# A fused gated-scan, GLU and routed-expert kernel: q/k/v loads and one store moved behind a pass's products, and another order of the lead-in

## The chip, the cores and the metric

The kernel runs on one core of a Trainium2 chip. The metric is the device time of one launch in microseconds (us). The times before are 1213.28, 1205.08 and 1212.21 us, median 1212.21 us.

## The reference

Three stages, all float32, sizes fixed:

```python
# 1. gated complex scan: B=4 batches, H=8 heads, S=768 steps, D=48
mag = sqrt(a_re**2 + a_im**2); scale = minimum(mag, 0.999) / (mag + 1e-6)
for t in range(S):
    S_re, S_im = a_re_n*S_re - a_im_n*S_im + k_t (outer) v_t, a_re_n*S_im + a_im_n*S_re
    y[t] = q_t . S_re
# 2. per token (3072 tokens of 384): RMS norm, then a gated layer with 1536 columns
x = (silu(xn @ w_gate) * (xn @ w_val)) @ w_out
# 3. top-1 routing over 8 experts (cosine logits / tau), then per expert
out[mask] = gate * (relu(x[mask] @ w1[e]) @ w2[e])
```

## The kernel before, in words

The scan is worked in chunks of 128 time steps, two chunks (u = 0 and 1) to a **pass**. A batch has 3 passes, so there are 12 passes, `NP = 12`, i = 0 to 11. A pass i holds, interleaved by a table written out by hand (`STEPS`, `ZERO_STEPS`, `ONE_STEPS`, ...): the scan's own steps ("lev") of pass i, the preparation ("pre", "sq") of pass i+1's decays, the gated layer ("glu", "finA") of pass i-1 and the tail of pass i-2 ("fin": last output chunk, routing logits). Each engine walks through the same table and issues its own part of each step in that order; semaphores alone tie the engines together. Two things come first: the **lead-in**, `SQUARES` and `FIRST_STEPS` (bodies -2 and -1), which turns the first two chunks' decays into magnitude, reciprocal, phase, sine and cosine before the first product can start.

The steps that matter here:

- "output" 0 to 3 (L1130, L1133) and "products" 0, 1 (L1145) on TensorE (PE): very many small products, 32 columns of weights by 48. They stand at a pass's end. A chunk that opens a batch has no state part (L1133), one that closes a batch has no "products". Only in the middle pass of a batch (i = 1, 4, 7, 10) do both chunks have both.
- "out" (L1184) and "gate" (L1168 to L1170) on PE: wide products of the gated layer, 384 or 256 columns.
- "sums" (L642 to L647 on VectorE (DVE), L509 to L514 on GpSimd (POOL)), "recip" (L652), "quotients" (L539, L543, POOL), "tangent", "double" (L926, L930, ScalarE (ACT)), "angle" (L665, DVE), "phase" (L1066, L1070 on PE, L671 to L679 on DVE), "sines" (L936 to L939, ACT), "own" (L526, L529 POOL; L659 DVE), "rotate" (in the lead-in L622, DVE), "signs" (L609, L611), "clear" (L614): the preparation's chain.

The loads of decays, q, k and v are issued by the SP queue (`decays`, `queries_and_keys`, `values`, all through L399), each 192 KB in rows of 192 bytes. Inside the loop of L450 they stand as decays(i+1), queries_and_keys(i+1), values(i), each held back only by the semaphore of its own buffer: q and k by `kcs_ready` (the rotation of that chunk is done, so q_t and k_t are free), v by `y_ready` and `kv_ready`. The gated layer's result of a chunk (x2) goes to DRAM by two stores a pass, both issued by ACT (L977): that of chunk 0 after finA's "out" 5, in the midst of "output" and "products", that of chunk 1 after "out" 11.

After the passes come a drain and then, in a second block (L1302 on), the experts in units of 480 rows, none of which this change touches.

Of the kernel before, what the change touches and what calls it, by code (L numbers as in the profile page):

```python
# [33 lines left out]
P = 128  # L34
# [5 lines left out]
U = 2  # L40
# [41 lines left out]
def going_on(n):  # L82

    return n - n // NC
# [8 lines left out]
def turned_by(i):  # L93
# [44 lines left out]
FIRST_STEPS = [("pre", step, u) for step, u in (  # L138
    ("roots", 0), ("roots", 1), ("masks", 0), ("signs", 0), ("sums", 0), ("signs", 1), ("sums", 1), ("recip", 0), ("recip", 1), ("clear", 0),
    ("quotients", 0), ("quotients", 1), ("tangent", 0), ("double", 0), ("angle", 0), ("phase", 0), ("tangent", 1), ("double", 1), ("angle", 1),  # L140
    ("own", 0), ("phase", 1), ("sines", 0), ("rotate", 0), ("own", 1), ("clear", 1), ("sines", 1), ("rotate", 1))]
ZERO_STEPS = [
# [70 lines left out]
def build(nc, q, k, v, a_re, a_im, w_gate, w_val, w_out, rms_g, emb, tau, w1, w2, out, xd):  # L213
# [11 lines left out]
    with top:  # L225
# [57 lines left out]
        with a:  # L283
# [68 lines left out]

            names = ("wo_loaded a_cleared masks_ready scales_ready whi_ready wdiff_ready wlo_ready xhi_ready small_loaded sq_ready m2_ready turns_ready mag_ready a1_ready den_ready rm_ready "
                     "signed_ready dd_ready rd_ready ima_ready rmd_ready t_ready r_ready rr_ready absre_ready at_ready th_ready "
# [38 lines left out]
            with nc.Block() as block:  # L393

                @block.sync
                def _(sp):
# [22 lines left out]
                    def values(i):  # L419
                        for u in range(U):  # L420

                            sp.wait_ge(sm["y_ready"], i * U + u + 1)
                            sp.wait_ge(sm["kv_ready"], going_on(max(i * U + u - 1, 0)) + CREDIT)
                            load(i, u, v_t, v, v_loaded)

                    def third(n):
# [4 lines left out]
                        sp.dma_start(landing[n % 3], (w_gate, w_val)[n % 2][:, at:at + THIRD].rearrange("(k p) f -> p k f", p=P)).then_inc(staged[n % 3], 16)  # L431

                    decays(0)
                    queries_and_keys(0)
# [15 lines left out]
                    for i in range(2, NP):  # L450
                        if 2 < i < NP - 1:
                            decays(i + 1)
                        if i < NP - 1:
                            queries_and_keys(i + 1)
                        values(i)

                    sp.wait_ge(sm["y_ready"], NU + CREDIT)
# [6 lines left out]
                def _(pool):  # L464
# [13 lines left out]

                    for t, val in ((ident, 0.0), (upto, 1.0), (last, 0.0), (halfpi, float(np.float32(np.pi / 2)))):
                        done(g.memset(t[:, :], val))  # L480
# [18 lines left out]
                    def body(i, stages):  # L499
                        np_ = (i + 1) * U  # L500
                        n0 = i * U
                        for stage, step, x in steps_of(i):
                            if stage not in stages:
                                continue
                            if step == "sums":
                                u = x
                                pool.wait_ge(sm["a1_ready"], np_ + u + 1)
                                pool.wait_ge(sm["den_ready"], np_ + u + 1)
                                g.tensor_tensor(dd[u][:, :, :], a1[u][:, :, :], den[u][:, :, :], ALU.mult).then_inc(sm["dd_ready"], 1)  # L509
                                pool.wait_ge(sm["signed_ready"], np_ + u + 1)  # L510
# [50 lines left out]
                def _(dve):  # L561
                    w = nc.vector

                    dve.wait_ge(sm["small_loaded"], 48)
                    link_n = 0
# [6 lines left out]

                    link(w.tensor_tensor(embs[:, :], emb_sb[:, :], emb_sb[:, :], ALU.mult))
                    link(w.tensor_reduce(embn[:, 0:1], embs[:, :], AX.X, ALU.add))
                    dve.wait_ge(consts, n_first)
# [16 lines left out]
                    def body(i, stages):  # L592
# [4 lines left out]
                        for stage, step, x in steps_of(i):  # L597
# [30 lines left out]
                            elif step == "names":  # L628
                                link_n = 3
                                dve.wait_ge(sm["emb_ready"], link_n)  # L630
                                link(w.tensor_scalar(embn[:, 2:3], embn[:, 1:2], 1e-6, None, ALU.add))
# [5 lines left out]
                            elif step == "sums":  # L637
# [7 lines left out]
                                for u in (x,):  # L645
                                    dve.wait_ge(sm["den_ready"], np_ + u + 1)
                                    w.scalar_tensor_tensor(out=rm[u][:, :, :], in0=mag[u][:, :, :], scalar=0.999, in1=mag[u][:, :, :],  # L647
                                                           op0=ALU.min, op1=ALU.mult).then_inc(sm["rm_ready"], 1)
# [175 lines left out]
                def _(act):  # L824
                    s = nc.scalar
                    act.dma_start(emb_sb[:, :], emb).then_inc(sm["small_loaded"], 16)
                    act.dma_start(gcol[:, :], rms_g.rearrange("(k p) -> p k", p=P), allow_slow_non_contiguous=True).then_inc(sm["small_loaded"], 16)
                    act.dma_start(tau_sb[:, :], tau.to_broadcast([P, 1])).then_inc(sm["small_loaded"], 16)
                    act.wait_ge(consts, n_first)

# [14 lines left out]
                    def body(i, stages):  # L845
                        np_, n0 = (i + 1) * U, i * U
                        m, e = i - 1, i - 2
                        for stage, step, x in steps_of(i):
# [20 lines left out]
                            elif step == "abs":  # L869
                                u = x  # L870
                                act.wait_ge(sm["m2_ready"], np_ + (U if stage == "sq" else 0) + u + 1)
                                s.activation(absre[u][:, :, :], re_t[u][:, :, :], ACT.Abs).then_inc(sm["absre_ready"], 1)
                            elif step == "masks":
                                act.wait_ge(sm["emb_ready"], 2)
                                s.activation(embn[:, 1:2], embn[:, 0:1], ACT.Sqrt).then_inc(sm["emb_ready"], 1)
# [95 lines left out]
                            elif step == "out" and x % OUT_PARTS == OUT_PARTS - 1:  # L971
# [4 lines left out]
                                act.wait_ge(sm["x2_ready"], chunk + 1 + ONE)  # L976
                                act.dma_start(xd[bass.ds(chunk * P, P), 0:HD], x2[s_][:, :]).then_inc(x2_stored[s_], 16)  # L977
                            elif step == "square":
# [686 lines left out]
```

## Time and profile before

| | us |
|---|---|
| runs | 1213.28, 1205.08, 1212.21 |
| median | 1212.21 |
| the profiled execution's own time | 1210.51 |
| its span, first to last instruction | 1208.2 |
| PE busy | 1124.7 (93%) |
| VectorE, ScalarE, GpSimd busy | 804.7, 625.7, 349.8 |
| mean granted clock of TensorE | 0.979 |

In the page's 40 slices of 30.2 us, passes 0 and 1 lie in slices 2 to 6, passes 2 to 11 in slices 6 to 29, and the experts in slices 31 to 40. A row of the timeline is: start, length, engine, line, operation, what is written and read, how many, and in brackets how long the engine stood idle before it and for whom. "<-issue" means that the engine waited for nothing that the profile shows.

### The profile page before, as it was taken

The numbers are of one execution on the slowest core, as the hardware profiler recorded it, in microseconds if no ns is written. First come the engines' busy times: TensorE is split into PE (matmuls) and PEld (weight loads), VectorE is DVE, ScalarE is ACT, GpSimd is POOL, SyncE is SP. The second block draws the span as 40 slices with busy tenths as digits, with TensorE's granted clock in tenths as the row PEclk, the third lists the DMA queues.
The fourth block names the chain that finished last, engine by engine and source line by source line (L and its number), as shares of the span: only waits on it lengthen the run. The fifth ranks groups of instructions, "written<-read, shape, count | busy, mean of one in ns | idle before, by whom it ended". The sixth has DMA issues, their size and how long they took to land. (4 is left out here: it accounts for less than half of the span.)

```text
span 1208.2 us, 45398 instructions
## 1 busy us (share of the span) xinstructions
PE 1124.7 (93%) x19443; PEld 976.5 (81%) x19443; DVE 804.7 (67%) x1615; ACT 625.7 (52%) x1388; POOL 349.8 (29%) x338
## 2 busy tenths in 40 slices
PE   1767899999999999999999999999998999999996
PEld 0446779788796979888797979788877999999996
DVE  5795968787775878787787777636276455545553
ACT  4857375564746465574647375543434334433442
POOL 7140433340605133331506042300002222232222
PEclk9988999999999999999999999999998999999999
DMA  8222421030302121030303020000305633344411
GB/s 170 63 71 43 106 48 36 4 80 3 81 4 56 28 44 40 19 65 3 81 4 76 9 48 10 16 15 4 119 9 186 210 114 107 126 144 137 141 40 32
DMA packets 157138, 78.30 MB, mean 65 GB/s; under 512 B 131029, under 2 KB 144866, under 8 KB 156960
## 3 DMA queue, kind: packets, MB, share of 16 engines
q1 hardware_dynamic: 148560, 59.04, 19.3%
q0 software_dynamic: 4384, 11.88, 3.6%
q10 hardware_dynamic: 4016, 4.73, 1.2%
q8 instruction: 145, 2.38, 0.8%
q14 instruction: 33, 0.27, 0.1%
HBM read 66.15 MB, written 10.67 MB: 64 GB/s over the span
## 5 line engine op out<-in xcount | busy, mean ns | idle before, releaser
L1184 PE MATMUL pO<-wo_sb,hid 128*128 128x384 f32 x576 | 208.8, 502 | 0.2 <-ACT x L975 0.2
L970 ACT ACTIVATE silu<-pGV 128x256 f32<-128x256 f32 x144 | 55.1, 383 | 206.6 <-PE pGV L1170 205.9
L1184 PEld LDWEIGHTS pO<-wo_sb,hid 128*128 128x128 f32 x576 | 104.0, 193 | 57.2 <-issue 2.9
L1168 PE MATMUL pGV<-xT_hi,wg_hi 128*128 128x256 f32 x432 | 134.2, 311 | 1.2 <-issue 1.2
L1518 ACT ACTIVATE h_hi<-pH 128x240 fp32r<-128x240 f32 x128 | 47.5, 371 | 158.8 <-PE pH L1463 158.8
L751 DVE TENSOR_TENSOR hid<-silu,pGV 128x256 f32<-128x256 f32 x144 | 59.3, 414 | 101.2 <-ACT silu L970 100.8
L526 POOL TENSOR_TENSOR qcs<-qin,kin 128x384 f32<-128x384 f32 x24 | 24.9, 1036 | 351.4 <-issue 329.5
L1169 PE MATMUL pGV<-xT_lo,wg_hi 128*128 128x256 f32 x432 | 121.9, 282 | 1.6 <-issue 1.6
L1170 PE MATMUL pGV<-xT_hi,wg_lo 128*128 128x256 f32 x432 | 121.8, 282 | 0.0
L1169 PE MATMUL pGV<-xT_lo,wv_hi 128*128 128x256 f32 x432 | 121.5, 281 | 0.0
L1168 PE MATMUL pGV<-xT_hi,wv_hi 128*128 128x256 f32 x432 | 121.5, 281 | 0.0
L1170 PE MATMUL pGV<-xT_hi,wv_lo 128*128 128x256 f32 x432 | 121.2, 281 | 0.0
L702 DVE TENSOR_TENSOR KT<-KT,PP 96x512 f32<-96x512 f32 x144 | 105.1, 730 | 0.0
L1632 DVE SCALAR_TENSOR_TENSOR h_lo<-pH,h_hi 128x240 fp32r<-128x240 f32 x128 | 52.2, 407 | 79.5 <-ACT h_hi L1518 79.5
L700 DVE TENSOR_TENSOR QT<-QT,PP 96x512 f32<-96x512 f32 x144 | 100.7, 699 | 4.4 <-PE pL L1094 4.0
L1169 PEld LDWEIGHTS pGV<-xT_lo,wg_hi 128*128 128x128 f32 x432 | 82.1, 190 | 5.1 <-issue 2.4
L1168 PEld LDWEIGHTS pGV<-xT_hi,wg_hi 128*128 128x128 f32 x432 | 81.9, 190 | 5.2 <-DVE xT_lo L743 0.8
L1170 PEld LDWEIGHTS pGV<-xT_hi,wg_lo 128*128 128x128 f32 x432 | 81.9, 190 | 0.4 <-issue 0.4
L1168 PEld LDWEIGHTS pGV<-xT_hi,wv_hi 128*128 128x128 f32 x432 | 81.6, 189 | 0.0
L1170 PEld LDWEIGHTS pGV<-xT_hi,wv_lo 128*128 128x128 f32 x432 | 81.6, 189 | 0.0
L1169 PEld LDWEIGHTS pGV<-xT_lo,wv_hi 128*128 128x128 f32 x432 | 81.5, 189 | 0.0
L1341 POOL DMA_INDIRECT out_dram<-yb,index_out x32 | 33.0, 1031 | 129.6 <-DVE yb L1627 97.4
(306 smaller groups left out, 3123.9 us busy)
## 6 DMA issues: line engine op xcount, KB each, us to landing
raw<-in_moe_w SPq DMA_DIRECT2D x20, 768.0 KB, 8.3
w_sb<-in_moe_w SPq DMA_DIRECT2D x16, 768.0 KB, 7.7
re<-in_a_re SPq DMA_DIRECT2D x24, 192.0 KB, 3.1
im<-in_a_im SPq DMA_DIRECT2D x24, 192.0 KB, 3.6
qin<-in_q SPq DMA_DIRECT2D x24, 192.0 KB, 3.0
kin<-in_k SPq DMA_DIRECT2D x24, 192.0 KB, 3.9
vin<-in_v SPq DMA_DIRECT2D x24, 192.0 KB, 4.0
routed_rows<-x ACTq DMA_DIRECT2D x24, 192.0 KB, 2.4
```

What stands on the lines that cost most here:

```text
L526: g.tensor_tensor(qk[u][:, :, :], q_t[u][:, :, :], k_t[u][:, :, :], ALU.mult).then_inc(sm["qk_ready"], 1)
L700: w.tensor_tensor(qr, qr, pv[:, :, 0:1].to_broadcast([D2, H * nb, L]), ALU.mult).then_inc(q_level[u], 1)
L702: w.tensor_tensor(kl, kl, pv[:, :, 1:2].to_broadcast([D2, H * nb, L]), ALU.mult).then_inc(k_level[u], 1)
L751: w.tensor_tensor(hid[:, f, :], act_g[f % 2], pGV[f % 2][:, TOKS:2 * TOKS], ALU.mult).then_inc(sm["h_ready"], 1)
L970: s.activation(act_g[f % 2], pGV[f % 2][:, 0:TOKS], ACT.Silu).then_inc(sm["act_ready"], 1)
L1168: mm.matmul(to, hi, x_hi[:, kk, :], start=(kk == 0), stop=False)
L1169: mm.matmul(to, hi, x_lo[:, kk, :], start=False, stop=False)
L1170: ins = mm.matmul(to, lo, x_hi[:, kk, :], start=False, stop=(kk == KC - 1))
L1184: ins = mm.matmul(pO[:, 0:HD], hid[:, f, s_ * P:(s_ + 1) * P], wo_sb[:, f, :], start=(f == 0), stop=(f == NF - 1))
L1341: g.indirect_dma_start(out, bass.IndirectOffsetOnAxis(ap=index_out[u][0:RB, s_:s_ + 1].bitcast(U32), axis=0), yb[u][0:RB, s_, :], None, bo ...
L1518: s.activation(h_hi[:, f, :], pH[f % 3][:, 0:ROWS], ACT.Relu).then_inc(sm["h_hi_ready"], 1)
L1632: w.scalar_tensor_tensor(out=h_lo[:, f, :], in0=pH[f % 3][:, 0:ROWS], scalar=0.0, in1=h_hi[:, f, :].bitcast(F32), op0=ALU.max, op1=ALU.sub ...
```

## The change

Two parts. In the passes: the SP queue now waits, in each round of the loop (i = 2 to 11), until all output and products of pass i-1 are done, then issues the store of x2's chunk 0 of pass i-2's gated result (which ACT no longer issues, except in the drain), then q and k of pass i+1 and v of pass i. In the lead-in: ACT loads its square-root table on a small operation of its own, before the decays have landed; the sum of squares of the expert names moves from DVE to an ACT operation in "masks"; the product `dd` of the first two chunks moves from POOL to DVE; the steps of the first chunk stand ahead of the second's, and the two "clear" steps come last.

```diff
 FIRST_STEPS = [("pre", step, u) for step, u in (
-    ("roots", 0), ("roots", 1), ("masks", 0), ("signs", 0), ("sums", 0), ("signs", 1), ("sums", 1), ("recip", 0), ("recip", 1), ("clear", 0),
...
+    ("roots", 0), ("roots", 1), ("masks", 0), ("signs", 0), ("sums", 0), ("recip", 0), ("quotients", 0), ("signs", 1), ("sums", 1),
...
+                    def store(m):
+
+                        sp.wait_ge(sm["x2_ready"], m * U + 1 + ONE)
+                        sp.dma_start(xd[m * U * P:(m * U + 1) * P, 0:HD], x2[0][:, :]).then_inc(x2_stored[0], 16)
...
                     for i in range(2, NP):
                         if 2 < i < NP - 1:
                             decays(i + 1)
+
+                        sp.wait_ge(sm["y_ready"], i * U + U)
+                        sp.wait_ge(sm["kv_ready"], going_on(i * U + U - 2) + CREDIT)
+                        store(i - 2)
                         if i < NP - 1:
                             queries_and_keys(i + 1)
                         values(i)
+                    store(NP - 2)
...
-                    for t, val in ((ident, 0.0), (upto, 1.0), (last, 0.0), (halfpi, float(np.float32(np.pi / 2)))):
+                    for t, val in ((halfpi, float(np.float32(np.pi / 2))), (ident, 0.0), (upto, 1.0), (last, 0.0)):
...
-                                g.tensor_tensor(dd[u][:, :, :], a1[u][:, :, :], den[u][:, :, :], ALU.mult).then_inc(sm["dd_ready"], 1)
+                                if i >= 0:
+                                    g.tensor_tensor(dd[u][:, :, :], a1[u][:, :, :], den[u][:, :, :], ALU.mult).then_inc(sm["dd_ready"], 1)
...
-                    link(w.tensor_tensor(embs[:, :], emb_sb[:, :], emb_sb[:, :], ALU.mult))
-                    link(w.tensor_reduce(embn[:, 0:1], embs[:, :], AX.X, ALU.add))
...
+                                    if i < 0:
+                                        dve.wait_ge(sm["a1_ready"], np_ + u + 1)
+                                        w.tensor_tensor(dd[u][:, :, :], a1[u][:, :, :], den[u][:, :, :], ALU.mult).then_inc(sm["dd_ready"], 1)
...
+                    act.wait_ge(consts, 1)
+                    s.activation(rms[:, 0:1], halfpi[:, :], ACT.Sqrt).then_inc(sm["root_resident"], 1)
+                    act.wait_ge(sm["root_resident"], 1)
...
+                                act.wait_ge(sm["small_loaded"], 48)
+                                s.activation(embs[:, :], emb_sb[:, :], ACT.Square, accum_out=embn[:, 0:1]).then_inc(sm["emb_ready"], 2)
...
-                                act.dma_start(xd[bass.ds(chunk * P, P), 0:HD], x2[s_][:, :]).then_inc(x2_stored[s_], 16)
+                                if x >= OUT_FIRST or i == NP:
+                                    act.dma_start(xd[bass.ds(chunk * P, P), 0:HD], x2[s_][:, :]).then_inc(x2_stored[s_], 16)
```

**The SP queue, one round of the loop.** Before, with the semaphores that each transfer waits for:

```order
L399 DMA im<-in_a_im 128x8x48
L399 DMA qin<-in_q 128x8x48 [waits kcs_ready]
L399 DMA kin<-in_k 128x8x48
L399 DMA qin<-in_q 128x8x48 [waits kcs_ready]
L399 DMA kin<-in_k 128x8x48
L399 DMA vin<-in_v 128x8x48 [waits kv_ready,y_ready] x2
```

And in the changed kernel:

```order
L399 DMA im<-in_a_im 128x8x48
L436 DMA routed_rows<-x 128x384 [waits x2_ready,kv_ready,y_ready]
L399 DMA qin<-in_q 128x8x48 [waits kcs_ready]
L399 DMA kin<-in_k 128x8x48
L399 DMA qin<-in_q 128x8x48 [waits kcs_ready]
L399 DMA kin<-in_k 128x8x48
L399 DMA vin<-in_v 128x8x48 [waits kv_ready,y_ready] x2
```

The store stands at the head of the group, and the queue being in order, all six loads behind it wait for the pass's products too.

**DVE, the lead-in.** Before, from the first chunk's "sums" to its phase (scratch is dd, then its reciprocal, then the angle; raw is the cleared buffer):

```order
L642 TENSOR_SCALAR sqre<-mag 128x384
L643 SCALAR_TENSOR_TENSOR rr<-scratch,mag 128x8x48
L647 SCALAR_TENSOR_TENSOR mag<-mag 128x384
L609 TENSOR_SCALAR half<-re 128x384
L611 SCALAR_TENSOR_TENSOR im<-half,im 128x384
L642 TENSOR_SCALAR sqre<-mag 128x384
L643 SCALAR_TENSOR_TENSOR rr<-scratch,mag 128x8x48
L647 SCALAR_TENSOR_TENSOR mag<-mag 128x384
L652 RECIPROCAL scratch<-scratch 128x384 x2
L614 MEMSET raw 128x1024
L665 SCALAR_TENSOR_TENSOR scratch<-sqre,half 128x384
```

And in the changed kernel:

```order
L651 TENSOR_SCALAR sqre<-mag 128x384
L652 SCALAR_TENSOR_TENSOR rr<-scratch,mag 128x8x48
L658 TENSOR_TENSOR scratch<-sqre,rr 128x384
L659 SCALAR_TENSOR_TENSOR mag<-mag 128x384
L664 RECIPROCAL scratch<-scratch 128x384
L617 TENSOR_SCALAR half<-re 128x384
L619 SCALAR_TENSOR_TENSOR im<-half,im 128x384
L651 TENSOR_SCALAR sqre<-mag 128x384
L652 SCALAR_TENSOR_TENSOR rr<-scratch,mag 128x8x48
L658 TENSOR_TENSOR scratch<-sqre,rr 128x384
L659 SCALAR_TENSOR_TENSOR mag<-mag 128x384
L677 SCALAR_TENSOR_TENSOR scratch<-sqre,half 128x384
```

The first reciprocal stands right behind the first chunk's sums, the second one behind the first chunk's angle, and the memset is gone from here to the end of the lead-in.

**ACT, the head of the lead-in.** Before:

```order
L867 ACT_TABLE_LOAD
L867 ACTIVATE sqre<-re 128x384
L868 ACTIVATE scratch<-im 128x384
L867 ACTIVATE sqre<-re 128x384
L868 ACTIVATE scratch<-im 128x384
L872 ACTIVATE scratch<-re 128x384 x2
L891 ACT_TABLE_LOAD
L891 ACTIVATE mag<-sqre 128x384 x2
```

And in the changed kernel:

```order
L842 ACT_TABLE_LOAD
L842 ACTIVATE rms<-halfpi 128x1
L882 ACTIVATE sqre<-re 128x384
L883 ACTIVATE scratch<-im 128x384
L882 ACTIVATE sqre<-re 128x384
L883 ACTIVATE scratch<-im 128x384
L887 ACTIVATE scratch<-re 128x384 x2
L908 ACTIVATE mag<-sqre 128x384 x2
L890 ACTIVATE hid,embn<-hid 8x384
```

One table load is left of two, and it stands ahead of the operation that waits for the decays.

## Rows read from the trace of the kernel before

**Rows 1.** The page: busy us (share) xinstructions; slices of 30.2 us; instruction queue.
```profile
PE 1124.7 (93%) x19443; PEld 976.5 (81%) x19443; DVE 804.7 (67%) x1615; ACT 625.7 (52%) x1388; POOL 349.8 (29%) x338
...
PE   1767899999999999999999999999998999999996
...
q8 instruction: 145, 2.38, 0.8%
```

**Rows 2.** Waits of PE, 150 to 900 us: total us, times, longest.
```profile
PE pG L1145 <- issue: 3.8, 3, 1.8
PE pM L1130 <- issue: 2.9, 4, 2.3
```

**Rows 3.** Timeline of PE at the end of pass 7.
```profile
575.24 0.62 PE L1145 MATMUL pL<-vin,raw 128*32 128x48 f32 x29 [0.39 <-issue]
...
582.34 0.20 PE L1130 MATMUL pM<-vin,raw 128*32 128x48 f32 x1 [2.29 <-issue]
```

**Rows 4.** Windows: us, PE busy (xmatmuls), PEclk, DMA share, GB/s.
```profile
571.63:575.24 3.61, 3.22 (x145) 1.00 0.02 5
575.25:582.33 7.08, 4.68 (x124) 1.00 0.45 99
582.34:591.58 9.24, 9.24 (x125) 1.00 0.41 78
375.46:379.26 3.80, 1.84 (x142) 1.00 0.58 137
...
781.28:785.05 3.77, 1.89 (x144) 1.00 0.17 57
445.75:456.65 10.90, 10.67 (x143) 1.00 0.67 128
...
380.08:383.49 3.41, 3.41 (x6) 0.50 0.90 168
786.30:789.70 3.40, 3.40 (x7) 0.50 0.30 58
```

**Rows 5.** Timeline of the SP queue, the same end of pass 7.
```profile
576.46 0.37 SPq L399 DMA_DIRECT2D qin<-in_q  x1
```

**Rows 6.** DMA queues, 575.3 to 579.6 us: packets, MB, share of 16 engines.
```profile
q1 hardware_dynamic: 2067, 0.39, 47.1%
```

**Rows 7.** DMA queues, 579.6 to 580.95 us.
```profile
q8 instruction: 1, 0.02, 5.9%
```

**Rows 8.** Timeline, the lead-in: ACT.
```profile
5.58 1.28 ACT L867 ACT_TABLE_LOAD   x1 [5.58 <-DMA im<-in_a_im]
...
9.80 1.28 ACT L891 ACT_TABLE_LOAD   x1
...
11.09 0.94 ACT L891 ACTIVATE mag<-sqre 128x384 f32<-128x384 f32 x2
```

**Rows 9.** Timeline, the lead-in: SP, DVE and POOL.
```profile
2.88 0.71 SPq L399 DMA_DIRECT2D im<-in_a_im  x1
...
11.64 0.36 DVE L642 TENSOR_SCALAR sqre<-mag 128x384 f32<-128x384 f32 x1 [1.41 <-ACT mag L891]
...
12.98 1.15 DVE L609 TENSOR_SCALAR half<-re 128x384 bf16<-128x384 f32 x1
...
14.17 1.30 DVE L611 SCALAR_TENSOR_TENSOR im<-half,im 128x384 f32<-128x384 bf16 x1
...
17.51 4.96 DVE L652 RECIPROCAL scratch<-scratch 128x384 f32<-128x384 f32 x2
...
20.49 0.99 POOL L539 TENSOR_TENSOR sqre<-scratch,sqre 128x384 f32<-128x384 f32 x1
...
22.63 0.91 DVE L614 MEMSET raw<- 128x1024 f32 x1 [0.16 <-issue]
...
26.89 1.30 DVE L665 SCALAR_TENSOR_TENSOR scratch<-sqre,half 128x384 f32<-128x384 f32 x1
```

**Rows 10.** DMA, time to landing of im's loads, 0 to 45 us.
```profile
DMA to landing us min/median/max: 3.3/4.0/4.6
```

More of the change, by code:

```diff
@@ L138 @@
 FIRST_STEPS = [("pre", step, u) for step, u in (
-    ("roots", 0), ("roots", 1), ("masks", 0), ("signs", 0), ("sums", 0), ("signs", 1), ("sums", 1), ("recip", 0), ("recip", 1), ("clear", 0),
-    ("quotients", 0), ("quotients", 1), ("tangent", 0), ("double", 0), ("angle", 0), ("phase", 0), ("tangent", 1), ("double", 1), ("angle", 1),
-    ("own", 0), ("phase", 1), ("sines", 0), ("rotate", 0), ("own", 1), ("clear", 1), ("sines", 1), ("rotate", 1))]
+    ("roots", 0), ("roots", 1), ("masks", 0), ("signs", 0), ("sums", 0), ("recip", 0), ("quotients", 0), ("signs", 1), ("sums", 1),
+    ("tangent", 0), ("double", 0), ("angle", 0), ("recip", 1), ("phase", 0), ("own", 0), ("quotients", 1), ("tangent", 1), ("sines", 0), ("double", 1),
+    ("angle", 1), ("own", 1), ("phase", 1), ("rotate", 0), ("sines", 1), ("rotate", 1), ("clear", 0), ("clear", 1))]
 ZERO_STEPS = [
@@ L351, in build @@
             totals = pM[:, EARLY * NE:2 * EARLY * NE]
-            names = ("wo_loaded a_cleared masks_ready scales_ready whi_ready wdiff_ready wlo_ready xhi_ready small_loaded sq_ready m2_ready turns_ready mag_ready a1_ready den_ready rm_ready "
+            names = ("wo_loaded root_resident a_cleared masks_ready scales_ready whi_ready wdiff_ready wlo_ready xhi_ready small_loaded sq_ready m2_ready turns_ready mag_ready a1_ready den_ready rm_ready "
                      "signed_ready dd_ready rd_ready ima_ready rmd_ready t_ready r_ready rr_ready absre_ready at_ready th_ready "
@@ L562, in _ @@
                     w = nc.vector
-                    dve.wait_ge(sm["small_loaded"], 48)
                     link_n = 0
@@ L629, in body @@
                                 link_n = 3
+                                dve.wait_ge(sm["small_loaded"], 48)
                                 dve.wait_ge(sm["emb_ready"], link_n)
```

## The prediction

> **What bounds the kernel now.** I read the page first, then PE's waits, then the timeline at the places that they named, then the DMA queues of single microseconds. The page shows one engine at the bound: PE is busy 93% of the span, and its row of slices stands at 9 from slice 7 to slice 28, where the other three engines have room [rows 1]. So in passes 2 to 11 an edit gains only what PE stands idle, or what its clock loses. PE's waits from 150 to 900 us are short and nearly all of one kind, "issue": the largest are 3.8 us in 3 waits before the products and 2.9 us in 4 before the output [rows 2]. No semaphore of another engine stands behind them. The longest, 2.29 us, is in the end of pass 7 [rows 3].
>
> What PE waits for there is its own code. The page has a DMA queue "instruction" with 145 packets and 2.38 MB [rows 1], 16.4 KB each; 19,443 products, each with its weight load, over 145 packets make 134 products a packet. I take such a packet for one block of PE's instructions, about 128 products. Rows of the windows bear it out: from the end of one such wait to the start or end of the next lie 124 to 145 products (those that reach over a window's rim are counted in it) [rows 4]. The small products of the output run through a block in about 2 us: a block that stands in them must have its successor at hand within that time.
>
> In a quiet case the successor takes 3.6 us from the start of the block before it (571.63 to 575.24, DMA share 0.02, ending in the 0.39 us wait) [rows 3, 4]. In the end of pass 4 and of pass 10 it takes 3.80 and 3.77 us, and in that of pass 7 it takes 7.08 us [rows 4]. There SP issues q and k of chunk 0 at 576.46 [rows 5]; until 579.6 queue q1 moves 2,067 packets and the instruction queue none [rows 6]; the instruction packet comes right after, at 579.6 to 580.95 [rows 7], and PE goes on at 582.34. The code is fetched behind the loads of q and k.
>
> **The loads and the store.** They now wait for the pass's output and products. No byte and no instruction of PE is added or taken. What this gives: in pass 7 the fetch should take the quiet 3.6 us instead of 7.08, shorter than the 4.8 us from 575.24 to where PE stood (582.34 less 2.29 is 580.05), so the whole 2.29 us wait goes [rows 3, 4]. In passes 4 and 10 the fetch gets from 3.8 to 3.6 us, 0.2 us each; about 1.6 us of wait stays in each, as the block itself is too short. Sum 2.7 us. Bounds: nothing, if the fetch was late for another reason, and 6.7 us, if all waits of these two lines go [rows 2].
>
> The clock is a second item. After the ends of passes 4 and 10, and not after that of pass 7, the granted clock is at 1.2 instead of 2.4 GHz for 3.4 us each (0.50 in the windows from 380.08 and 786.30), with PE busy throughout [rows 4]: 1.7 us lost each time. Since the waits that stood just ahead of them get hardly shorter, I count no gain; the bound is 3.4 us.
>
> What is queued behind the new waits: q and k of pass i+1, v of pass i and the next round's decays. All are wanted most of a pass later: q and k by "own", v by the output, the decays by the squares at its end. The store loses at most the few microseconds to the pass's end, and ACT asks for it only in the "logits" step, late in the next pass. ACT is rid of one DMA issue per pass, which is worth nothing with PE at the bound. The seven transfers now start together after the products, 7 x 0.19 MB. In rows 6 0.39 MB kept the 16 engines busy for 47.1% of 4.3 us, so 1.34 MB make 6.9 us of full DMA (an estimate). There PE runs wide products: the block at pass 5's end lasts 10.90 us [rows 4], more than 6.9 + 3.6 for the next fetch; that at pass 7's end lasts 9.24 us, but begins in the output (the second row of rows 3 is one), so its successor is asked for ahead of the burst. Hidden, at a price of 0; without that cover see the slower rival.
>
> **The lead-in.** It stands alone at the head of the span, so its chain counts one for one as far as the next chain takes it over. Before, the chain is: ACT's squares behind a table load of 1.28 us, a second load of 1.28 us, magnitude at 11.09 [rows 8]; DVE's sums at 11.64, both reciprocals from 17.51, second angle ending at 28.19 [rows 9]. Now, step by step:
> - ACT: the second chunk's decays, issued at 2.88 [rows 9], land after up to 4.6 us [rows 10], at 7.5. From the start of the first squares (5.58 + 1.28) to the magnitude are 4.2 us, of which 1.28 are the second load [rows 8]. Of the sum 2.56 us of loads, the wait for that landing eats about 1: magnitude at 9.6, 1.5 us earlier.
> - DVE: its sums still start 0.55 us later, at 10.1. They take 1.34 (11.64 to 12.98) plus dd, which is now DVE's: 0.56, like its other products of this size; beside POOL 1.30, as its signs [rows 9]. First reciprocal at 12.0 instead of 17.51, done (4.96 / 2) at 14.5.
> - POOL: two products of 0.99, until 16.5. DVE meanwhile does the second chunk's signs, and at the same time as POOL these take 1.15 and 1.30 [rows 9]: until 17.0. Sums with dd 1.9, until 18.9; the first angle 0.5 to 1.3; the second reciprocal 2.5, until 21.9 to 22.7.
> - POOL's two products 2.0, until 23.9 to 24.7; the second angle 0.56, or 1.30 as before [rows 9]: it ends at 24.4 to 26.0, against 28.19.
>
> A gain of 2.2 to 3.8 us. I take 2.3, near the low end, since each DVE operation with a POOL product beside it is long in the rows. The two memsets (0.91 each [rows 9]) leave the chain between the chunks and stand after the rotations; I cost them at 0, because ACT still copies transposed tiles for PE then. If that cover is gone they cost 1.8, which leaves 0.5: bounds 0.5 and 3.8.
>
> **The sum.** 1210.51 (the profiled execution's own time) - 2.7 - 2.3 = 1205.5. The median of the runs is 1.7 above that execution, so I forecast 1207.2, rounded 1207.
>
> **The rivals.**
> - The loads are innocent: the late fetch in pass 7 is chance, or the fetch is late in any case. For it: passes 4 and 10 wait as well, and 10 has a DMA share of only 0.17 [rows 4]. Against it: the order of packets in rows 6 and 7. Then only the lead-in is left: 1212.2 - 2.3 = 1210.
> - The Trainium skill ("Runtime: NRT & Kernel Launch", "Instruction fetch mechanics") says that code comes in 16 KiB blocks of 256 instructions through a DMA queue of the engine's own, mostly hidden; the block size agrees with rows 1, the hiding does not with rows 3, and by it the sum would be the first rival's. The same skill ("DMA: Bandwidth & Descriptors", "Queues, rings and completion order") says that a DMA engine takes turns between its queues packet by packet, by which a fetch would lose only a turn to the loads, and the sum would again be the first rival's. The packets of rows 6 and 7 don't look like turns.
> - The lead-in's gain is taken over: pass 0 has its own waits for code and for weights, and PE's slices 2 to 4 stand at 7, 6 and 7 [rows 1]. Then only the 2.7: 1209.5.
> - Slower: the burst after the products holds back the code of the next block. It decides from the point at which burst and fetch (6.9 + 3.6 = 10.5 by the estimate) pass the 9.24 and 10.90 us of the blocks named above; if the burst lasted 12 us and no fetch got ahead of it, pass 7's would stall 12 + 3.6 - 9.24 = 6.4 and pass 5's 4.7 us, each with a clock fall of 1.7: 14.5 lost, 5 gained, so 1212.2 + 9.5 = 1221.7. For it: one queue now holds it all. Against it: there is traffic in both blocks before as well (DMA share 0.41 and 0.67), and PE is busy 9.24 of 9.24 and 10.67 of 10.90 us [rows 4].
> - Both parts give more: the clock falls go too (3.4), and the lead-in gives 3.8: 1207.2 - 3.4 - 1.5 = 1202.3.
> - That the change doesn't do what it says can be excluded for the loads by the order of SP's queue, not for the chain.
>
> **How the numbers follow.** The forecast (both parts, no clock) 0.48; innocent loads 0.17; lead-in taken over 0.14; slower 0.05; more 0.16. The range for 8 in 10: from 1202, the last case, to 1212, the two middle ones with 2 us of the spread that the three runs show; the slower case and some of the runs' own scatter (1205 to 1213) stay out. One per cent is 12 us, about what a measurement can tell from no change: faster than 1200 would take the last case and luck of 2 us, 0.07; slower than 1224 the burst and more, 0.02; within 1% 0.91.
>
> **What would show it.** In the changed kernel's trace: no q1 packets in the output and products; the wait in pass 7 gone, those of passes 4 and 10 at 1.2 to 1.7 us; ACT's magnitude near 9.6, DVE's first reciprocal near 12.0, its second angle ending between 24.4 and 26. Wrong would be: waits at the same places at the same lengths with quiet queues (the first rival), new "issue" waits within 15 us of a pass's end (the slower one), or the end of pass 0 at the old time in spite of an early angle.

## The result, and the profile after

| us | before | changed |
|---|---|---|
| median of the runs beside each other (20 each) | 1208.72 | 1202.64 |
| lowest, highest | 1203.85, 1213.28 | 1198.89, 1206.56 |
| the profiled execution's own time | 1210.51 | 1202.25 |
| its span | 1208.2 | 1200.5 |

The ratio is 0.9944, 95% interval [0.9928, 0.9959]. The medians lie 6.1 us apart and the ratio makes 6.8 us, half a per cent, which 20 runs on each side do tell from nothing. The median of before is 3.5 us below the median of the three runs that the prediction started from. So the forecast of 1207 missed the time by 4.4 us, of which 3.5 are the base; the forecast of the difference was -5.0 (1212.2 to 1207.2) against -6.1. Against the base as it came out, 1207 would have been a gain of 1.7 us.

The page of the changed kernel, the rows that answer to [rows 1], and its queues (packets, MB, share of 16 engines):

```profile
PE 1121.5 (93%) x19443; PEld 975.2 (81%) x19443; DVE 803.1 (67%) x1615; ACT 626.0 (52%) x1390; POOL 346.6 (29%) x336
...
q1 hardware_dynamic: 150144, 61.21, 20.5%
...
q8 instruction: 145, 2.38, 0.8%
q10 hardware_dynamic: 2432, 2.57, 0.7%
```

The products are the same 19,443, and yet PE is busy 3.2 us less (1124.7 in [rows 1]). Equal work in less busy time is a matter of the clock. That is the first hint of where the prediction fell short.

PE's waits from 150 to 900 us (total us, times, longest), which answer to [rows 2]:

```profile
PE pG L1163 <- issue: 2.7, 2, 1.5
...
PE pM L1148 <- issue: 1.8, 3, 1.4
```

L1163 and L1148 are L1145 and L1130 of before: 6.7 us have become 4.5. The timeline of the end of pass 7, for [rows 3]:

```profile
572.29 0.62 PE L1163 MATMUL pL<-vin,raw 128*32 128x48 f32 x29 [0.39 <-issue]
572.85 2.85 PE L1202 MATMUL pO<-wo_sb,hid 128*128 128x384 f32 x8
...
575.62 0.29 PE L1148 MATMUL pM<-vin,raw 128*32 128x48 f32 x8
...
578.50 0.20 PE L1148 MATMUL pM<-vin,raw 128*32 128x48 f32 x1 [1.40 <-issue]
```

The wait that was to vanish is 1.40 us long instead of 2.29. The windows of PE (us, busy, products, granted clock, DMA share, GB/s), for [rows 4]:

```profile
572.29:578.50 6.21, 4.70 (x124) 1.00 0.01 3
578.50:587.74 9.24, 9.24 (x125) 1.00 0.83 143
374.33:377.88 3.55, 1.85 (x142) 1.00 0.02 5
776.93:780.08 3.15, 1.90 (x145) 1.00 0.02 5
377.88:393.53 15.65, 15.65 (x123) 1.00 0.80 147
```

```profile
780.08:797.50 17.42, 17.42 (x122) 1.00 0.19 47
```

No load is left in the queues in the three ends, only the packet of code (DMA share 0.01 and 0.02 instead of 0.45, 0.58 and 0.17), the blocks run in 6.21, 3.55 and 3.15 us instead of 7.08, 3.80 and 3.77, and behind passes 4 and 10 the clock stays at 2.4 GHz, where before it stood at 1.2 for 3.4 us each.

To see where along the span the time went, I cut it at three of PE's events: the first product of level 0 (pL from QT and KT), and the first transposes of pass 2 and of pass 11 (pT from rr). The same windows before:

```profile
44.32:178.78 134.46, 109.01 (x2514) 0.91 0.26 65
178.78:789.81 611.03, 600.05 (x12991) 0.99 0.17 36
789.81:1208.20 418.39, 400.93 (x3881) 0.98 0.31 100
```

and after the change:

```profile
41.97:177.05 135.08, 109.80 (x2514) 0.90 0.24 61
177.05:783.14 606.09, 596.54 (x12991) 1.00 0.19 37
783.14:1200.50 417.36, 399.85 (x3881) 0.98 0.32 100
```

Of the 7.7 us of span, 2.35 are won before level 0, 0.6 are lost in passes 0 and 1, 4.9 are won in passes 2 to 10 (1.4 of them in idle time, 10.98 to 9.55, and 3.5 in busy time), and 1.0 behind them. Single profiles scatter, so I let the experiments say which of these are the change's.

### The profile page after: what moved, and what is told of

The parts are those of the page before. It is cut to its first block and busy times, and to the rows that moved or that the text cites. A ratio compares the mean times of both kernels' runs of the same rounds, so it can differ in the third digit from the quotient of the medians.

```text
span 1200.5 us, 45413 instructions
## 1 busy us (share of the span) xinstructions
PE 1121.5 (93%) x19443; PEld 975.2 (81%) x19443; DVE 803.1 (67%) x1615; ACT 626.0 (52%) x1390; POOL 346.6 (29%) x336
## 5 line engine op out<-in xcount | busy, mean ns | idle before, releaser
L1202 PE MATMUL pO<-wo_sb,hid 128*128 128x384 f32 x576 | 205.3, 495 | 0.2 <-ACT x L992 0.2
```

The costliest lines, as they stand in the source:

```text
L1202: ins = mm.matmul(pO[:, 0:HD], hid[:, f, s_ * P:(s_ + 1) * P], wo_sb[:, f, :], start=(f == 0), stop=(f == NF - 1))
```

## The experiments

Four kernels a time ran on one chip and shared the runs of the kernel before (1210.15, 1208.66 and 1207.7 us median in the three groups). "Stretch" is the window from pass 2's to pass 11's first transposes; its idle time is its length less PE's busy time. These columns come from one profiled execution each, the median from all runs. "Pass ends" are PE's waits of over 1 us, for nothing that the profile shows, in the last 8 us of a pass, from pass 1 on.

| kernel | median us | ratio [95%] | passes 0, 1 | stretch | its busy | its idle | waits at pass ends |
|---|---|---|---|---|---|---|---|
| before (profile shown) | 1208.72 | 1 | 134.5 | 611.0 | 600.1 | 11.0 | 4: 1.79, 7: 2.29, 10: 1.77 |
| e1 before again | 1209.55 | 0.9994 [0.9975, 1.0012] | 136.7 | 609.8 | 599.6 | 10.2 | 4: 2.08, 7: 1.77, 10: 1.11 |
| e3 lead-in alone | 1206.42 | 0.9975 [0.9951, 0.9999] | 135.9 | 610.0 | 599.1 | 10.9 | 4: 1.81, 7: 2.28, 10: 1.70 |
| e2 loads alone | 1207.26 | 0.9977 [0.9957, 0.9996] | 136.9 | 607.2 | 597.1 | 10.1 | 4: 1.53, 7: 1.22, 10: 1.40 |
| e8 loads, no store | 1204.86 | 0.9973 [0.9956, 0.9989] | 137.6 | 605.7 | 598.1 | 7.6 | 4: 1.53, 10: 1.80 |
| changed (profile shown) | 1202.64 | 0.9944 [0.9928, 0.9959] | 135.1 | 606.1 | 596.5 | 9.6 | 4: 1.53, 7: 1.40, 10: 1.14 |
| e4 changed again | 1201.63 | 0.9940 [0.9919, 0.9961] | 133.8 | 604.4 | 596.4 | 8.1 | 4: 1.52, 10: 1.67 |
| e9 traffic back | 1206.87 | 0.9981 [0.9961, 1.0002] | 136.7 | 607.6 | 596.6 | 11.0 | 4: 1.81, 7: 2.40, 10: 1.25 |
| e10 traffic doubled | 1208.03 | 0.9992 [0.9966, 1.0019] | 137.3 | 610.2 | 598.6 | 11.5 | 4: 1.79, 7: 2.24, 10: 1.50 |
| e5 changed, 64 shifted | 1202.81 | 0.9950 [0.9929, 0.9971] | 131.9 | 606.6 | 596.6 | 10.0 | 1: 1.22, 4: 1.05, 6: 1.45, 10: 1.59 |
| e7 changed, 192 shifted | 1201.72 | 0.9949 [0.9928, 0.9970] | 133.3 | 604.8 | 595.7 | 9.1 | 3: 1.27, 4: 1.32, 7: 1.37, 9: 1.12 |
| e6 changed, 128 shifted | 1197.86 | 0.9916 [0.9890, 0.9942] | 130.8 | 606.0 | 597.9 | 8.2 | 7: 1.86, 10: 1.65 |
| e11 the same again | 1198.52 | 0.9909 [0.9883, 0.9935] | 132.1 | 606.0 | 597.9 | 8.2 | 7: 1.85, 10: 1.40 |
| e12 before, 128 shifted | 1201.90 | 0.9951 [0.9930, 0.9973] | 131.2 | 605.1 | 596.0 | 9.1 | 3: 1.21, 7: 1.92, 10: 1.04 |

**The halves apart (e1 to e4, e8).** My theory after the first comparison: the loads' part and the lead-in's each give some 3 us and add up. The rivals: one of them gives it all, or they need each other.

e1 is the kernel before with nothing changed.

> The unchanged kernel, as a yardstick. All theories: ratio 1.00 to itself within 0.2%. The theory that the moved loads spare two falls of the clock ("clock theory") expects waits of 1.7 us or more in the ends of passes 4 and 10 again, and in most executions a fall of the granted clock to 1.2 GHz for 3.4 us right behind each. The theory that the falls come and go by chance ("chance theory") expects this profile to differ from the first in where they are, at the same waits.

e2 takes the SP queue's new order and the moved store into the kernel before:

```diff
+                        sp.wait_ge(sm["y_ready"], i * U + U)
+                        sp.wait_ge(sm["kv_ready"], going_on(i * U + U - 2) + CREDIT)
+                        store(i - 2)
                         if i < NP - 1:
                             queries_and_keys(i + 1)
```

> Only the loads and the store are moved; the lead-in is as before. By the prediction's terms: 2.7 us faster (ratio 0.998), waits of about 1.6, 0 and 1.6 us in the ends of passes 4, 7 and 10. Clock theory: 4.5 to 6 us faster (ratio 0.995 to 0.996), waits of 1.5, 1.4 and 1.1 us as in the changed kernel, and no fall of the clock behind passes 4 and 10. Chance theory: 1.3 to 2 us faster (0.9985), falls in some executions.

e3 takes the changed kernel and puts these lines back as they were; e4 is the changed kernel once more.

> Only the lead-in is changed; q, k, v and the store are issued as before. By the prediction's terms: 2.3 us faster (0.998), the second angle ends near 26.0 us, and what is gained there is still there at the end of pass 1. Clock theory: 1 to 2 us faster (0.9985 to 0.999), since pass 0 keeps a part, and both falls behind passes 4 and 10 are there again. Chance theory: 3 to 4 us faster, the larger part of the whole.

> The changed kernel again, on the same chip as the two halves. All theories: ratio 0.993 to 0.996. Clock theory: no fall behind passes 4 and 10 and the sum of the two halves' gains. Chance theory: this profile has one or two falls in passes 2 to 11.

e8, in the second group, is e2 with its two waits alone: q, k and v move, and the store stays with ACT in its old place.

> The kernel before with q, k and v moved behind the products, but the store of x2's chunk 0 left to ACT in its old place in the midst of the output; the lead-in as before. If q and k were what held up the fetch: waits of 1.5, 1.2 and 1.4 us as with store and loads moved, no fall of the clock behind passes 4 and 10, and 2.8 us faster than before (0.9977). If the store was: waits of 1.8, 2.3 and 1.7 us, falls in one or two of passes 4, 7 and 10, and the time of before (1.000).

Measured, by the ratios: the loads 2.8 us (0.9977), the lead-in 3.0 us (0.9975), the whole 6.8 (0.9944) and 7.3 (0.9940): the halves add up within their intervals. e8 gives what e2 gives (0.9973), so the store's place counts for nothing that can be told; q, k and v do it. Not all that I expected came. e2 was to gain 4.5 to 6 us by the clock theory and gained 2.8, about the prediction's own 2.7, though its interval reaches to 5.2. In e1 the wait of pass 10 is 1.11 us without a fall, and pass 7 has one instead; e3 has a fall behind pass 4 alone; e8 has one behind pass 10, where none was expected. In the stretch the seven profiles fall into two groups: 611.0, 609.8, 610.0 us where the loads are in their old place, 607.2, 605.7, 606.1, 604.4 where they are moved, means 610.3 and 605.9. Idle time falls from a mean of 10.7 to 8.8 us, busy time from 599.6 to 597.0. So 4.44 us are won there, 1.85 in waits and 2.59 in busy time. Falls of the clock account for nearly all of the latter: the three profiles of the first kind hold five falls of 3.4 us within the stretch, the four of the second hold one; at 1.7 us lost in each, that is 2.8 us a profile against 0.4. The runs put the moved loads lower, at 2.8 (e2), 3.3 (e8) and 4.2 us (e3 to e4), so 4.4 is at the upper end.

Single profiles say little of falls that come and go, but every run has its mean granted clock on record. One less this clock, times the span, is the time that the clock takes where PE is busy. Its mean over the runs is 27.2, 27.0 and 26.6 us for the kernel before in the three groups, 25.8 in e3, 24.4 in e2, 25.1 in e8, and 23.6 and 23.9 for the changed kernel (standard errors 0.5 to 0.9 us). So the moved loads are worth 2.8 (e2) and 2.0 us (e8) by the clock alone, which is most of what they gain.

**Is it the traffic? (e9, e10.)** A move changes order, waits and traffic at once. e9 keeps the changed kernel, and lets q and k be loaded once more at their old place, ahead of the new one:

```diff
+                    def extra(i):
+                        for m in range(1):
+                            for u in range(U):
+                                sp.wait_ge(sm["kcs_ready"], i * U + u + 1)
...
+                                load(i, u, q_t, q, extra_loaded)
+                                load(i, u, k_t, k, extra_loaded)
...
                             decays(i + 1)
+                        if i < NP - 1:
+                            extra(i + 1)
```

> The changed kernel, with q and k of the next pass loaded twice in passes 2 to 10: once more at their old place (each chunk's as soon as its buffers are free, in the middle of the output), and then at their new place as the change has it, with the same bytes to the same buffers; every other load stays at its new place. Theory A (traffic of loads during the output holds up PE's code and brings on the clock falls): pass 2 to the start of pass 11 goes from 604 to 607 us back to 609 to 611, waits there from a sum of 5 to 7.5 back to about 8.3, a clock fall or two of 3.4 us come back, and the time is 3 to 5 us above the changed kernel: ratio 0.997 to 0.998. Rival B (what counted was something else of the change: the order of the store, ACT rid of an issue, v's place): it stays at 604 to 607, ratio 0.994. Rival C (the doubled transfers themselves cost at the new place): above 611.

e10 does so twice (`range(2)`), the second time when the first pair has landed.

> As the run before, but q and k are loaded three times: twice at the old place (the second pair after the first has landed), once at the new one. Theory A: waits and falls at least as with one extra pair, the stretch at 610 to 614 us, ratio 0.998 to 1.002. Rival B (traffic there is not the cause): 604 to 607, ratio 0.994. If one extra pair costs its 4 us and the second nothing, what counts is one fetch that meets a load, not the amount of traffic.

Measured: 0.9981, 4 to 5 us over the changed kernel, with the interval [0.9961, 1.0002] barely touching that of e4. Rival B falls by the time, and so does C, for the stretch stays under 611 (607.6). Theory A has the time right and its stretch wrong: 609 to 611 were expected, with falls. The stretch's idle time is back at 11.0 us, and the waits of passes 4 and 7 at 1.81 and 2.40. No fall of the clock is in this profile, one of 3.4 us in that of e10, but over all runs the clock's share is back where it was before: 26.7 us in e9 and 26.3 in e10, against 23.6 and 23.9 in the changed kernel. The second pair adds nothing that the intervals can tell: where one fetch has met a load, more loads count for little. How the fetch in pass 7 stands, in the timeline of e9, and in its window from the block's start (us, then busy time and count of PE, PEld, DVE, ACT and POOL, granted clock, DMA share, GB/s):

```profile
580.55 0.20 PE L1162 MATMUL pM<-vin,raw 128*32 128x48 f32 x1 [2.40 <-issue]
```

```profile
573.35:580.55 7.20, 4.69 (x124) 3.05 (x124) 7.03 (x8) 2.87 (x7) 5.39 (x3) 1.00 0.37 70
```

and its DMA packets, first from 573.4 to 577.7 us (the loads, no instruction packet), then the instruction queue from 577.7 to 579.2:

```profile
DMA packets 2055, 0.39 MB, mean 91 GB/s; under 512 B 2055, under 2 KB 2055, under 8 KB 2055
...
q8 instruction: 1, 0.02, 5.3%
```

That is the picture of [rows 6, 7] again: the packet begins at 577.76, 4.42 us after its block's start at 573.35, the same 4.42 us as before (575.24 to 579.66). Now the changed kernel, whose queues are empty from 572.3 to 576.13, and which has its one instruction packet in the microsecond behind:

```profile
DMA packets 0, 0.00 MB, mean 0 GB/s; under 512 B 0, under 2 KB 0, under 8 KB 0
...
q8 instruction: 1, 0.02, 5.7%
```

Nothing is in the way, and the packet still begins only at 576.13, 3.84 us after the block's start at 572.29. By this pair of profiles the loads cost the late fetch 0.6 us and 3.84 us were there in any case. The other profiles don't bear out the second half. In e4, the same kernel once more, PE comes into this block at 570.02, nothing moves until 571.37, and the packet follows in the microsecond behind 571.3; PE runs through with no wait over 0.21 us:

```profile
DMA packets 0, 0.00 MB, mean 0 GB/s; under 512 B 0, under 2 KB 0, under 8 KB 0
...
q8 instruction: 1, 0.02, 8.2%
...
574.46 0.29 PE L1148 MATMUL pM<-vin,raw 128*32 128x48 f32 x7 [0.21 <-issue]
```

The same block in all nine profiles of unshifted code (its start is 29 small products ahead of the wide ones, where a wait of PE marks it in five of them):

| kernel | loads in the block | packet after the block's start, us | wait at its end, us |
|---|---|---|---|
| before, e1, e3, e9, e10 | yes | 4.42, 4.10, 4.75, 4.42, 4.75 | 2.29, 1.77, 2.28, 2.40, 2.24 |
| e2, changed | no | 3.84, 3.84 | 1.22, 1.40 |
| e4, e8 | no | 1.37, 1.92 | none, none |

Without loads the fetch starts late in two profiles and early in two; with them it is never early. In pass 4 it starts 0.9 us after the block's start in the four profiles without loads and 1.1 to 1.7 in the five with them. In all ten blocks with loads the packet begins when 1,876 or more of the burst's 2,080 packets have begun, in three behind the last. And after each of the 39 waits over 1 us at a pass's end, in all 14 stretches, PE goes on 2.2 to 2.9 us after the packet's start: these waits are waits for code.

**Where blocks of code end (e5 to e7, e11, e12).** If the waits sit where PE's blocks end, some instructions ahead of everything must move them. N products of 8 columns, 4 instructions each, stand ahead of PE's first work (N = 16, 32, 48 for shifts of 64, 128 and 192 instructions); they write a PSUM region that is overwritten later, and nothing of the result is left out:

```diff
                     pe.wait_ge(consts, n_first)
+                    for _ in range(16):
+                        mm.matmul(pO[0:32, 0:8], ident[:, 0:32], upto[:, 0:8], start=True, stop=True)
```

> The changed kernel with 16 small extra products (32 columns by 8, into a buffer that is free) on PE ahead of the lead-in's first product, where PE stands idle: 64 more PE instructions, a quarter of a block of code, and no other change. Block theory (what is left of the waits in the ends of passes 4, 7 and 10 is set by where the edges of the code blocks fall in the 176 small products of a chunk's output and products, about 13, 87 and 33 products in): the edges move by 32 products; passes 4 and 7 lose their wait (under 0.5 us), pass 10 keeps one of 1 to 2 us near the first product of the run. Traffic theory (the rest of the waits comes from transfers): waits of 1.5, 1.4 and 1.1 us at the same products as in the changed kernel. Time by block theory 1 to 3 us less than the changed kernel, ratio 0.992 to 0.994; by traffic theory the same as it, 0.994.

> As the run before with 32 extra products, 128 instructions, half a block. Block theory: no wait over 0.5 us in passes 4 and 10, one of 1 to 2 us in pass 7; other waits for code may turn up elsewhere in the passes. Traffic theory: the waits of the changed kernel, unmoved.

> As before with 48 extra products, 192 instructions, three quarters of a block. Block theory: a wait of 1 to 2 us in pass 4, none over 0.5 in passes 7 and 10. Traffic theory: the waits of the changed kernel, unmoved.

Measured: in the nine profiles without a shift the waits stand at the ends of passes 4, 7 and 10 and nowhere else. With a shift they stand at 1, 4, 6, 10, or at 7 and 10, or at 3, 4, 7, 9. They do move with the blocks' ends, though only six of nine places came as I had worked out: pass 4 kept 1.05 us with 64, pass 10 kept 1.65 with 128, pass 7 kept 1.37 with 192. Shifts of 64 and 192 leave the time as it was (0.9950, 0.9949), where I had expected 1 to 3 us less from 64; so the tiny products by themselves gain nothing. That of 128 gives 1197.86 us, below both kernels. It had 6 runs only, so it ran again, and the kernel before was given the same shift.

> The changed kernel with 32 tiny products (128 instructions) ahead of PE's work, once more, as 6 runs are few for the 4 us that it showed over the changed kernel. Theory: the places where PE's blocks of code end matter; the 4 us lie in passes 0 and 1 (130.8 us from level 0 to pass 2 there against 133.8 to 135.1): 1198 us, ratio 0.991 to 0.993, and 130 to 132 us for that stretch. Rival (chance of six runs): 1201 to 1203, ratio 0.994 to 0.995.

> The kernel before with the same 32 tiny products ahead of PE's work. If the shift's gain stands by itself (blocks end at better places in passes 0 and 1, which both kernels share): ratio 0.995 to 0.998, the stretch from level 0 to pass 2 at 131 to 133 us instead of 134.5 to 136.7, and passes 2 to 11 unchanged at 610. If the gain needs the changed lead-in's timing: ratio 0.999 to 1.001.

Measured: 1198.52 us, 0.9909: the gain of 3 to 5 us over the changed kernel holds in both groups, and all 11 runs with this shift (highest 1200.02) lie below both medians of the changed kernel. The kernel before gains 5.8 us by the shift alone (0.9951), about as much as by the whole change. My expectation that its stretch would stay at 610 was wrong:

```profile
44.42:175.64 131.22, 108.56 (x2514) 0.92 0.27 67
175.64:780.71 605.07, 596.00 (x12992) 1.00 0.18 36
```

605.07 us with the loads in their old place, without a fall of the clock. This profile is of the fastest of nine runs, 1.3 us under their median, but the clock's share over all nine is low too: 22.3 us against 26.6, and no higher than in e11 (22.7). On the shifted code the change is worth 3.4 us by the medians (1201.90 to 1198.52) and 5.1 by the ratios (0.9951 to 0.9909), which have an interval of 2 to 3 us on each side; so it is likely, and not shown, that it is worth less there. In the profiles none of it lies in the stretch (605.1 and 606.0). So by these profiles and clocks the moved loads pay with the blocks' ends where they are in the unshifted code, and nothing in the stretch with the ends 128 instructions on. For the changed kernel the shift's gain is not in the stretch either (606.0 against 606.1 and 604.4) but in passes 0 and 1: 130.8 and 132.1 us against 135.1 and 133.8. These passes scatter by 3 us between profiles of one code path (134.5 to 137.6 in the four with the old lead-in and no shift), and e5 shows 131.9 at an unchanged median, so this place is likely and not shown.

## Why the prediction was right or wrong

**The lead-in: right in size, and in most of its steps.** ACT's timeline in the changed kernel, for [rows 8] (start, length, operation; in brackets the idle time ahead of it):

```profile
2.68 1.28 ACT L842 ACT_TABLE_LOAD   x1 [2.68 <-issue]
...
7.54 0.52 ACT L882 ACTIVATE sqre<-re 128x384 f32<-128x384 f32 x1 [0.91 <-DMA im<-in_a_im]
...
9.53 0.92 ACT L908 ACTIVATE mag<-sqre 128x384 f32<-128x384 f32 x2
```

The table is loaded while the decays are on their way, the landing at 7.5 eats 0.91 us (forecast: about 1), and magnitude starts at 9.53 (9.6; 11.09 before). DVE's, for [rows 9]:

```profile
10.07 0.36 DVE L651 TENSOR_SCALAR sqre<-mag 128x384 f32<-128x384 f32 x1
...
11.92 2.55 DVE L664 RECIPROCAL scratch<-scratch 128x384 f32<-128x384 f32 x1
14.38 0.30 DVE L617 TENSOR_SCALAR half<-re 128x384 bf16<-128x384 f32 x1
14.71 1.24 DVE L619 SCALAR_TENSOR_TENSOR im<-half,im 128x384 f32<-128x384 bf16 x1
15.87 1.15 DVE L651 TENSOR_SCALAR sqre<-mag 128x384 f32<-128x384 f32 x1
...
18.46 1.35 DVE L677 SCALAR_TENSOR_TENSOR scratch<-sqre,half 128x384 f32<-128x384 f32 x1
...
19.74 2.54 DVE L664 RECIPROCAL scratch<-scratch 128x384 f32<-128x384 f32 x1
...
24.63 1.33 DVE L677 SCALAR_TENSOR_TENSOR scratch<-sqre,half 128x384 f32<-128x384 f32 x1 [0.77 <-POOL rr L554]
```

Forecast were 10.1, 12.0, about 18.9, and an end of the second angle between 24.4 and 26.0: it is 24.63 + 1.33 = 25.96, at the late end. Two steps were off and nearly cancel: the second chunk's signs were over at 15.9 instead of 17.0, as the first of them took 0.30 us and not 1.15, and the sums with dd took 2.6 us (15.87 to 18.5) and not 1.9. Both angles beside POOL took the long 1.3. Against 28.19 that is 2.2 us, and level 0 came 2.35 us earlier (44.32 to 41.97; 42.12 in e4, 41.26 in e3). Forecast 2.3. The memsets cost nothing there, as forecast. e3 alone gives 3.0 us by its ratio. The rival that passes 0 and 1 take it over is not borne out by the medians, though one pair of profiles shows 0.6 us of it.

**The loads: the step that failed is the cause of pass 7's late fetch.** I wrote that the code is fetched behind the loads, that with quiet queues the fetch takes 3.6 us, and that so the whole 2.29 us would go. The packet does come with the end of the burst, but that costs it little: 0.3 to 0.9 us against the late quiet case (3.84 us), where I had taken the whole 7.08 less 3.6. And quiet queues don't make the fetch quick: its packet alone starts after 3.84 us in two of four profiles, and PE goes on 2.4 us behind it. I took the 3.6 us of the neighbouring block, another mix of products, for the time of every quiet fetch. In the two early profiles (1.37 and 1.92 us) the wait goes whole, as forecast. These two came into the block without a wait ahead of it, the two late ones with 0.31 and 0.39 us. What sets the moment of the request stays open, and with it whether the moved loads bring the early case: two of four against none of five can be chance. Over the profiles of unshifted code the wait in pass 7 went from 2.29, 1.77 and 2.28 to 1.22, 1.40 and twice to nothing over 0.25: a mean of 1.5 us won, not 2.29. Passes 4 and 10 were forecast at 0.2 us each: pass 4 gave 0.4 (mean 1.89 to 1.53), pass 10 none (1.53 to 1.50). The sum is 1.9 us where the forecast had 2.7.

The Trainium skill ("DMA: Bandwidth & Descriptors", "Queues, rings and completion order") has a DMA engine take turns between its queues packet by packet, by which a fetch would lose only a turn to the loads. I had set that aside for the look of [rows 6, 7]. The loss of 0.3 to 0.9 us is small against a burst whose packets run for 2.2 us (577.49 to 579.66 before), but in three of ten blocks the fetch begins behind the last load all the same; these runs don't decide between the two. The rule's consequence, the first rival at 1210, fell: e2, e8 and e9 show that the loads do cost.

**The clock: a second step that failed, a term sized at nothing that measured 2.6 us.** The two falls of [rows 4] stood behind the waits of passes 4 and 10; as these would get hardly shorter, I counted no gain and named 3.4 us as the bound. The waits did stay (1.53 and 1.14 in the changed kernel), the falls went. Over the stretches of all 14 profiles, a fall begins within a few us of the wait at a pass's end in 9 of the 15 cases with 1.77 us or more, and in none of the 24 with 1.0 to 1.70. So a few tenths of a microsecond less of waiting were worth more by the clock than by itself. It is a count and not a mechanism: waits of 2.28, 2.29 and 2.40 us had no fall behind them. Over all runs the clock's share fell by 2.8 and 2.0 us with the loads moved (e2, e8; standard errors 0.8 and 1.0), and e9 and e10 put it back. So this term and the loads' have the same cause; how a wait of 2 us brings on a fall is not shown. Waits 1.85 and clock 2.59 are 4.44 us by the stretches; 2.35 for the lead-in makes 6.8, between the 6.1 and the 8.5 us (1210.15 to 1201.63) by which the two sets of medians differ. That is the rival "both parts give more" (chance 0.16) in its clock, not in its lead-in. That its 1202.3 stands so near the measured time is luck: it was 9.9 us below a base that was 3.5 too high.

**The slower rival** did not come. SP's queue in the changed kernel:

```profile
579.91 0.34 SPq L436 DMA_DIRECT2D routed_rows<-x  x1
580.30 1.13 SPq L399 DMA_DIRECT2D qin<-in_q  x1
...
583.73 2.05 SPq L399 DMA_DIRECT2D vin<-in_v  x2
```

The burst's packets run from about 581 to 588.5 us, 7.4 us against 6.9 in the estimate, and fill the block behind the products (DMA share 0.83, shown above). PE is busy 9.24 of its 9.24 us all the same, because the successor's packet stands at 579.88, ahead of the burst, as forecast. No new wait of over 1 us stands behind any pass's end of the stretch.

**The base.** The forecast set 1.7 us on top of the profiled execution to reach the median of three runs. With 20 runs the median lies 1.8 us below it. Three runs that reach over 8 us give no base that is good to 2.

## What to carry to other kernels

Where PE runs through a block of its code in 2 or 3 us of small products, look at three things together: what the queues carry at that moment, what stands in the block, and where the block happens to end. A load moved out of such a stretch can pay, and tiny instructions ahead of everything can pay as much, as one of three shifts did here: try both, and judge a change of half a per cent on more than one placement of the code, since a shift alone moved the kernel before by 5.8 us, as much as the whole edit, and the edit itself gave 6.1 us on one placement and 3.4 on another by the medians. When a wait stands ahead of a fall of the clock, give the fall a chance of its own in the sum even if the wait only shrinks.

## What the runs showed of the hardware

- 128 instructions ahead of PE's work, in themselves useless, made the kernel before 5.8 us and the changed one 3 to 5 us faster (1201.90 from 1207.7; 1197.86 and 1198.52 against 1202.64 and 1201.63); 64 and 192 changed nothing. e6 is the fastest of all, 0.9916 [0.9890, 0.9942].
- With no loads in the queues the fetch of the next block starts 0.8 to 0.9 us after the start of a block of pure small products. Where eight wide products stand near its head it starts after 3.84 us in two profiles and after 1.37 and 1.92 in two, with the same code. PE goes on 2.2 to 2.9 us after the packet's start.
- 2,080 packets of loads in the way put that fetch 0.2 to 0.8 us later in pass 4 (five profiles) and 0.3 to 0.9 us in pass 7, against its late quiet case.
- The clock's share of a run (one less the granted clock, times the span) is 26.6 to 27.2 us in the kernel before, 23.6 and 23.9 in the changed one, 26.7 and 26.3 with the traffic back, and 22.3 in the kernel before shifted by 128 instructions.
- The stretch's length less idle time is 595.7 to 597.1 us in the seven profiles without a fall of the clock in it, and 597.9 to 600.1 in the seven with one or two. With 1.7 us taken off for each fall all 14 lie between 595.7 and 597.4: waits and clock together account for what differs there.
